# Reordering the gram products, one silu of the last tile and the last store in a channel-attention and two-MLP kernel

**Profile.** The page is one execution under the profiler, slowest core; times in us unless marked ns, Lnnn a source line. Parts: engine busy times, 40 slices in busy tenths (PEclk is TensorE's granted clock), DMA queues, the critical chain, the costliest instruction groups (busy, mean ns, idle before and its releaser), DMA issues.

```text
span 1010.4 us, 20469 instructions
## 1 busy us (share of the span) xinstructions
PE 1004.2 (99%) x8402; PEld 994.3 (98%) x8402; DVE 925.3 (92%) x1019; ACT 792.1 (78%) x857; POOL 1.5 (0%) x14
## 2 busy tenths in 40 slices
PE   9999999999999999999999999999999999999998
PEld 9969999999999999999999999999999999999998
DVE  7989999999999999998887799999999999999962
ACT  7888878878878788787777788778877877877842
POOL 0000000000000000000000000000000000000000
PEclk9999999999999999999999999999999999999999
DMA  8830014031230331314146501101101101102010
GB/s 278 293 121 21 20 40 145 23 126 64 88 142 22 126 120 49 126 32 178 43 167 240 187 2 43 42 2 43 42 3 42 43 2 43 39 5 69 22 63 17
DMA packets 22347, 80.19 MB, mean 79 GB/s; under 512 B 2032, under 2 KB 8432, under 8 KB 21232
## 3 DMA queue, kind: packets, MB, share of 16 engines
q1 hardware_dynamic: 22256, 78.91, 22.4%
HBM read 49.81 MB, written 29.10 MB: 78 GB/s over the span
## 4 chain that ended last, share of the span: by engine, by line
PE 98%; ACT 1%; DVE 0%; DMA 0%; issue 0%; ACTq 0%
PE banks L1510 31%; PE banks L1513 31%; PE banks L1514 31%; PE banks L1521 2%; PE banks L1523 2%; PE banks L1564 1%; PE banks L1525 1%; DMA qk_raw<-qk 0%; PE banks L1547 0%; ACT g_hi L689 0%; DVE qk_lo L968 0%; DVE g_lo L1182 0%; ACT qk_hi L517 0%; ACT work L666 0%; DVE work L1164 0%
## 5 line engine op out<-in xcount | busy, mean ns | idle before, releaser
L1513 PE MATMUL banks<-g_lo,w1out 128*128 128x256 f32 (+1 forms) x736 | 205.2, 279 | 0.0
L1510 PE MATMUL banks<-g_hi,w1out 128*128 128x256 f32 (+1 forms) x736 | 205.1, 279 | 0.0
L1514 PE MATMUL banks<-g_hi,w1out 128*128 128x256 f32 (+1 forms) x736 | 205.1, 279 | 0.0
L1510 PE MATMUL banks<-g_hi,o2w 128*128 128x256 f32 (+1 forms) x640 | 178.4, 279 | 1.1 <-DVE g_lo L1176 1.0
L1510 PE MATMUL banks<-xf_hi,h1w 128*128 128x256 f32 (+1 forms) x640 | 178.7, 279 | 0.0
L1513 PE MATMUL banks<-g_lo,o2w 128*128 128x256 f32 (+1 forms) x640 | 178.3, 279 | 0.0
L1514 PE MATMUL banks<-g_hi,o2w 128*128 128x256 f32 (+1 forms) x640 | 178.2, 278 | 0.0
L1513 PE MATMUL banks<-xf_lo,h1w 128*128 128x256 f32 (+1 forms) x640 | 178.2, 278 | 0.0
L1514 PE MATMUL banks<-xf_hi,h1w 128*128 128x256 f32 (+1 forms) x640 | 178.1, 278 | 0.0
L1513 PE MATMUL banks<-xf_lo,h2w 128*128 128x256 f32 (+1 forms) x640 | 178.1, 278 | 0.0
L1510 PE MATMUL banks<-xf_hi,h2w 128*128 128x256 f32 (+1 forms) x640 | 178.1, 278 | 0.0
(11 more groups left out here) (171 smaller groups left out, 2292.2 us busy)
## 6 DMA issues: line engine op xcount, KB each, us to landing
w_scr<-w_split SPq DMA_DIRECT2D x8, 1792.0 KB, 7.1
qk_raw<-qk SPq DMA_DIRECT2D x23, 512.0 KB, 4.4
h2w<-w_scr SPq DMA_DIRECT2D x4, 1792.0 KB, 7.4
o2w<-w_scr SPq DMA_DIRECT2D x4, 1792.0 KB, 7.8
form<-v_tiles SPq DMA_DIRECT2D x11, 512.0 KB, 3.7
x_scr<-xo SPq DMA_DIRECT2D x11, 512.0 KB, 2.7
form<-x_scr SPq DMA_DIRECT2D x11, 512.0 KB, 4.1
y_tiles<-xo SPq DMA_DIRECT2D x11, 512.0 KB, 5.0
```

The lines of the kernel that those rows point to most:

```text
L1510: nc.tensor.matmul(out, w_hi, m_hi, start=start, stop=False, skip_group_check=True)
L1513: nc.tensor.matmul(out, w_hi, m_lo, start=False, stop=False, skip_group_check=True)
L1514: return nc.tensor.matmul(out, w_lo, m_hi, start=False, stop=stop, skip_group_check=True)
```

**Starting point.**

- median of 3 runs: 1012.05 us (1011.97 to 1012.88)
- the profiled execution: 1012.15 us, span 1010.4 us
- PE (TensorE matmul) busy: 1004.2 us, 99% of the span
- DVE (VectorE) busy: 925.3 us, 92%
- ACT (ScalarE) busy: 792.1 us, 78%
- share of PE in the chain that ended last: 98%
- granted TensorE clock: 1.00 in every stretch read
- waits of PE shown: 1.0 us for `ones` at the start, 0.3 for `qk_lo` (L968), 0.6 for `eT` (L1326), 1.0 for `g_lo` (L1176)
- start to start of back-to-back matmuls: gram L1521 and L1523 (384 columns) 0.17 us, L1525 (256 columns) 0.12 us; second MLP, 256 columns, 0.11 to 0.12 us
- gram chunk of two rows, TensorE alone: 1.87 us start to start
- the end: last matmul starts at 1006.95, last copy (DVE L1235, 128x384) 1007.32 + 0.56 us, span ends at 1010.4

**Task.**

```python
# q, k, v: (1, 6016, 256); tau scalar; two MLPs with d_ff = 2048
qn = q / (norm(q, axis=1) + 1e-6)                 # norms over the 6016 tokens
kn = k / (norm(k, axis=1) + 1e-6)
s = kn.transpose(0, 2, 1) @ qn / tau              # 256 x 256
a = exp(s - s.max(-1)); a /= a.sum(-1) + 1e-9
x = v @ a                                         # 6016 x 256
h = x @ w_in1; x = (h * cos(h)) @ w_out1          # first MLP
h = x @ w_in2; y = (h / (1 + exp(-h))) @ w_out2   # second MLP, gate silu
```

**Patch.** Three places. In the gram stage the product of high parts is taken out of `grams`: a chunk first runs its four high products, which need only `qk_hi`, and waits for `qk_lo` after them; the first row's high products may start before any low part is there, and the warm-up is 10 products, not 12. In the last tile ScalarE does `silu(ALL - 1)`, `hi_s` and `hi_13` first and `silu_unit(0)` after them, and `hi_24(ALL - 1)` ahead of `silu_unit(1)`. The last copy out of PSUM on VectorE is done in two, each with a store of its own. Besides, in the softmax `scale_of_k(0)` goes behind `norm2_of_k(1)` on VectorE.

```diff
-    WARM_UP = 12
+    WARM_UP = 10
...
-                for d in range(KC):
-                    sp.wait_ge(end_moved[d], 1)
-                    sp.dma_start(y_of[0][:, 2 * d:2 * d + 2, :], xo[:, 2 * d:2 * d + 2, 0:N[0]]).then_inc(y_last[d], 16)
+                sp.wait_ge(end_moved[0], 1)
+                sp.dma_start(y_of[0][:, 0:2, :], xo[:, 0:2, 0:N[0]]).then_inc(y_last[0], 16)
+                for half in range(2):
+                    sp.wait_ge(end_moved[1], half + 1)
+                    sp.dma_start(y_of[0][:, 2 + half, :], xo[:, 2 + half, 0:N[0]]).then_inc(y_last[1 + half], 16)
...
                 hi_24(ALL - 2)
-                silu_unit(0)
                 silu(ALL - 1)
                 hi_s(ALL - 1)
                 hi_13(ALL - 1)
+                silu_unit(0)
+                hi_24(ALL - 1)
                 silu_unit(1)
-                hi_24(ALL - 1)
                 copy_out(TILES - 2)
...
-                    nc.vector.tensor_copy(xo[:, 2 * d:2 * d + 2, 0:N[0]],
-                                          banks[:, Y_BANKS[d], :, 0:N[0]]).then_inc(end_moved[d], 1)
+                    for half in range(2):
+                        nc.vector.tensor_copy(xo[:, 2 * d + half, 0:N[0]],
+                                              banks[:, Y_BANKS[d], half, 0:N[0]]).then_inc(end_moved[d], 1)
...
                 raw_scores(0)
-                scale_of_k(0)
                 squares_of_k(1)
                 norm2_of_k(1)
+                scale_of_k(0)
                 scores_of(0)
...
-                def grams(slot, r, k, begin, end):
+                def gram_hi(slot, r, k, begin, end):
+                    w = slice(k * (2 * C - P), k * (2 * C - P) + P)
+                    m = slice(k * P, k * P + S_COLS)
+                    nc.tensor.matmul(s_hh[k][:, 0:S_COLS], qk_hi[:, slot, r, w], qk_hi[:, slot, r, m],
+                                     start=begin, stop=end)
+
+                def gram_cross(slot, r, k, begin, end):
                     w = slice(k * (2 * C - P), k * (2 * C - P) + P)
                     m = slice(k * P, k * P + S_COLS)
                     q_cols = slice((1 - k) * P, (1 - k) * P + C)
                     q = slice(P, P + C)
-                    nc.tensor.matmul(s_hh[k][:, 0:S_COLS], qk_hi[:, slot, r, w], qk_hi[:, slot, r, m],
-                                     start=begin, stop=end)
                     nc.tensor.matmul(s_cross_ps[k][:, 0:S_COLS], qk_hi[:, slot, r, w], qk_lo[:, slot, r, m],
                                      start=begin, stop=False)
                     return nc.tensor.matmul(s_cross_ps[k][:, q_cols], qk_lo[:, slot, r, w], qk_hi[:, slot, r, q],
...
                 def chunk(c, slot):
                     pe.wait_ge(qk_hi_ready, c + 1)
+                    for r in range(CH):
+                        for k in range(KC):
+                            gram_hi(slot, r, k, False, False)
                     pe.wait_ge(qk_lo_ready, c + 1)
                     for r in range(CH):
                         for k in range(KC):
-                            mm = grams(slot, r, k, False, False)
+                            mm = gram_cross(slot, r, k, False, False)
                     mm.then_inc(chunk_done, 1)
...
+                pe.wait_ge(row0_hi_ready, 1)
+                for k in range(KC):
+                    gram_hi(0, 0, k, True, False)
+                pe.wait_ge(qk_hi_ready, 1)
+                for k in range(KC):
+                    gram_hi(0, 1, k, False, False)
                 pe.wait_ge(row0_lo_ready, 1)
                 for k in range(KC):
-                    grams(0, 0, k, True, False)
-                pe.wait_ge(qk_hi_ready, 1)
+                    gram_cross(0, 0, k, True, False)
                 pe.wait_ge(qk_lo_ready, 1)
                 for k in range(KC):
-                    mm = grams(0, 1, k, False, False)
+                    mm = gram_cross(0, 1, k, False, False)
                 mm.then_inc(chunk_done, 1)
```

More of the change, by code:

```diff
@@ L351, in channel_attention_two_mlps @@
         end_moved = [sem(f"end_moved_{d}") for d in range(KC)]
-        y_last = [sem(f"y_last_{d}") for d in range(KC)]
+        y_last = [sem(f"y_last_{part}") for part in range(3)]
         relay_done = sem("relay_done")
@@ L1540, in last_chunk @@
                         end = c == N_CHUNKS - 1 and r == chunk_rows(c) - 1
-                        mm = grams(c % RING, r, k, False, end)
+                        gram_hi(c % RING, r, k, False, end)
+                        mm = gram_cross(c % RING, r, k, False, end)
                     if end:
```

**Effect.** The edit hardly moved the run time (-0.22%).

| | before | after |
|---|---|---|
| median | 1012.67 us (17 runs, 1011.92 to 1013.60) | 1010.29 us (17 runs, 1009.57 to 1012.10) |
| ratio | | 0.9978, 95% interval 0.9971 to 0.9986 |
| profiled execution, span | 1010.4 us | 1008.0 us |
| granted TensorE clock | 1.00 | 1.00 |

The kernel became 0.22% faster, 2.2 us by the ratio and 2.4 us by the two medians and by the two spans. The medians of before here are from more runs than the three ahead of the prediction.

What follows compares the result with a forecast made beforehand. TensorE's stream, busy for 99% of the span, was taken to bound the kernel. 0.70 (gram) + 0.07 (softmax) + 1.6 (last step) = 2.4 us, so 1012.05 becomes 1009.7 us; range 1008.9 to 1010.7, 8 in 10.

Steps and rivals of the forecast that it cites:

- the last step: Last full step of the second MLP: full step's silu goes first, TensorE's wait and two slow restarts go; about 1.6 us.
- the gram order: Start of gram stage: four high products of chunk 1 fill TensorE's wait for low parts; everything behind moves 0.70 us earlier.
- no new wait behind: Gram stage from chunk 2 on: high parts lead by over a microsecond, so no new wait was expected.
- The strongest case against the forecast: Loads pace gram stage, 0.70 us given back; narrow tile's units late, split store 0.2 later: 1012.3 us; chance of slower 0.03.
- The two small terms: Softmax reordering, about 0.07 us, and the split last store, 0 give or take 0.2 us.
- The softmax order: Softmax chain behind the gram products: its own reordering gives about 0.07 us.
- The split store: End of kernel: half the bytes behind the last copy, but a copy and an issue added; 0, give or take 0.2 us.

**Why the prediction was right.**

The forecast was 1009.7 us, 2.4 us less than 1012.05, mainly from one order of ScalarE's list. Measured were 1010.29 us, inside its range of 1008.9 to 1010.7, and a gain of 2.2 us by the ratio 0.9978 (0.9971 to 0.9986), 2.40 us by the spans. The time lies 0.6 us above the forecast mainly because the forecast started from a median of 1012.05 us, of three runs, where 17 runs of the same kernel gave 1012.67. That the gain agrees so closely is in part luck. By the two profiled executions the 2.40 us are 1.60 from the last step, 0.39 from the gram order in place of the forecast 0.70, 0.10 from the softmax, 0.13 at the end, and 0.18 from a first load that happened to land earlier.

The main cause is the last full step of the second MLP. ScalarE ran the first silu of the narrow tile, whose input TensorE finished only near 967 us, ahead of the silu of the full step, whose inputs were there near 963.5. The full step's silu stood behind it in ScalarE's list and started only at 967.71. The low parts of that step came at 972.1 and TensorE had wanted them at 971.0. With this one order changed and everything else as before, the kernel took 1010.69 us against 1012.43 (ratio 0.9985, interval 0.9976 to 0.9994), and the stretch between two copies that enclose the step fell from 440.79 to 439.20 us. The whole change has the same 439.20, and the five other kernels with the old order have 440.76 to 440.80. The forecast for this term was 1.6 us, the measured value 1.59. It came out so near since it was not the listed wait of 0.98 us that was counted, but the whole stretch of 24 output matmuls against the same number at their usual distance. With the wait go two slow restarts (start to start 0.23 us in place of 0.11 to 0.12), a second, unlisted stop of 0.3 us before the matmul at 974.60, and the 0.16 us by which the listed wait begins later than the next matmul was due. Together these are 1.68 us; about 0.1 us of it comes back as time since the 24 matmuls then stand 0.118 us apart and not 0.114.

The step that was off is the gram stage. The prediction had four high products of chunk 1 filling the wait for its low parts, worth 0.70 us, and no new wait behind. The 0.70 is what the reordering gives TensorE as long as nothing stops it: with the loads of k and q cut to a quarter of their columns from chunk 4 on, old against new order is 1012.31 against 1011.63 us, and 0.71 us at the last gram matmul. With full loads it is not all kept. In the profiled execution of the change the gram stage ended 0.57 us earlier, and 0.18 of that was the first load, so 0.39 to the order; about 0.3 us went in a stop at 46.24 us for the low parts of the last chunk but one.

The error in reading was to take the lead of the high parts over TensorE, more than a microsecond from chunk 2 on, as enough to expect no new wait. The low parts decide at the tail, where the last three chunks keep the old order. In the profiled execution of before, the low parts of the last chunk but one were done 0.9 us before TensorE came to them, and about 0.15 us of that passes between the end of the low parts and the start of a matmul that waited for them (8.40 to 8.55 us in chunk 1 of before). So some 0.77 us were to spare; in the kernel after TensorE came there 0.88 us sooner and the low parts 0.13 us later. They were later because ScalarE had waited 0.58 us for a load three chunks earlier, and VectorE, at 1.74 us a chunk against TensorE's 1.87, makes up only 0.13 us a chunk. That chain is read from one trace; with short loads there was no such stop.

How much the loads take differs from one execution to the next. With the gram part alone, one load was late by so much that ScalarE waited 2.42 us for it; TensorE stood for high and low parts, and the stage ended at 51.86 us, 0.9 us later than before. But late loads are no cost of the new order alone: with the gram order of before, and only the softmax order and the last store changed, the stage ended at 51.51 us, 0.55 us later than in the profiled execution of before. The median with the gram part alone was 1012.07 against 1012.43 us (ratio 0.9995, interval 0.9986 to 1.0004), which fits a gain of about half a microsecond but doesn't show one by itself. The strongest case against the forecast was that the loads pace the gram stage, so that its 0.70 us is given back, and that the narrow tile's units become late. In the profiled execution of the change, TensorE gave back about 0.3 us behind a late load, and the narrow tile's units took none.

The two small terms were of the size given. The softmax order was put at 0.07 us and is 0.10 to 0.12 by the traces. The split store was put at nothing, give or take 0.2, and gave about 0.1: last matmul to end of span 3.32 and 3.31 us with it, 3.37 to 3.45 without, in six executions. From the last copy's end to the end of the span it was 2.5 us with 196,608 bytes in the last store and 2.3 us with half of them, while the two copies take 0.06 us more than the one. The Trainium skill, "DMA: Bandwidth & Descriptors", section "Anatomy of one DMA — SWDGE (gpsimd) path", puts a transfer on the GpSimd path at a fixed cost of about 2.0 us and its bytes at 436 GB/s; by that halving the bytes saves an estimated 0.23 us. These traces are of stores issued from SyncE, and their 0.2 us agrees with it, the span being given to 0.1 us.

The Trainium skill, "TensorE: Matmul & The Clock Gate", section "Back-to-back issue gap", gives for an isolated matmul at full clock N / 2.4 + 2.5 ns, that is 109 ns for 256 columns and 163 ns for 384. The traces here are not of that case: at a granted clock of 1.00, in a stream where each matmul has a weight load of its own, they show 0.113 to 0.118 us and 0.175 to 0.177 us from start to start, 4 to 9% more. The sum was made with the measured distances.

What stays open is how much of the gram part's 0.70 us is kept on average with full loads: the interval of the times runs from a gain of 1.4 us to a loss of 0.4, and the kernel meant to take the late stop away moved the products of the last chunk, where the stop belongs to the last but one. The two fewer warm-up products were not tried apart from the rest of the gram part either.

**What to carry to other kernels.**

- In an engine that runs its list in order, look for an instruction with late inputs ahead of one with early inputs and an impatient reader; here one swap on an engine that was 78% busy was worth 1.6 us of a TensorE that was 99% busy. Size such a stop by the whole stretch, from the last undisturbed start to the next, against the same matmuls at their usual distance: a wait listed at 1.0 us cost 1.6.
- Filling a wait at the start of a stream moves the consumer forward everywhere behind it. Before the full gain is booked, read the margin of every later buffer against its producer, at the tail too, and in more than one execution if loads are behind it.
- To see what an order is worth without the noise of loads, shorten the loads in both kernels and compare their times; a part of the input is then left out, so such kernels are for timing only.

**What the runs showed of the hardware that was not expected.**

The time at which the loads of k and q land differs from one execution to the next by more than the whole gram gain. Three kernels have the same gram order and full loads: the kernel before, the one with ScalarE's order alone, and the one with only softmax order and last store changed. The last of VectorE's low parts was ready at 46.6, 46.9 and 48.0 us in their profiled executions; in the last of them ScalarE had waited 1.23 us for the load of the last chunk.

TensorE's pace also differs between executions, with no wait, the granted clock at 1.00 and the same share of DMA. The window from 122 to 146 us holds only back-to-back matmuls. In the kernel before, and in the profiled execution with short loads and the old order, at 1013.81 us the second longest of its eleven:

```profile
122.00:146.00 24.00, 24.00 (x214) 24.00 (x213) 23.12 (x24) 18.43 (x18) 0.10 (x1) 1.00 0.20 61
```

```profile
122.00:146.00 24.00, 24.00 (x207) 24.00 (x206) 22.19 (x24) 17.50 (x19) 0.10 (x1) 1.00 0.20 62
```

(columns: window, its length, busy time and count of TensorE's matmuls, its weight loads, VectorE, ScalarE and GpSimd, granted clock, DMA share, GB/s.) There are 214 matmuls in one and 207 in the other, with starts 0.113 to 0.114 against 0.118 us apart for 256 columns. The second kernel was level with the first at 55.45 us and was 1.7 us behind it from 158 us to the end, which is the whole difference of their spans. What sets the slower pace stays open; no run here was made for it.
